# Attention's turns pipelined over four, with the norm's tail between the products of the first unit

**Profiler page.** The page is one execution under the profiler, slowest core; times in us unless marked ns, Lnnn a source line. Parts: engine busy times, 40 slices in busy tenths (PEclk is TensorE's granted clock), DMA queues, the critical chain, the costliest instruction groups (busy, mean ns, idle before and its releaser), DMA issues.

```text
span 2011.9 us, 25866 instructions
## 1 busy us (share of the span) xinstructions
PE 1980.5 (98%) x10204; PEld 1784.4 (89%) x10204; DVE 805.1 (40%) x1390; ACT 821.3 (41%) x1414; POOL 1147.0 (57%) x858
## 2 busy tenths in 40 slices
PE   7899999999999999999999999999999999999999
PEld 6788988988888989889888988989888998889888
DVE  4755556555264323334333332233432333223332
ACT  5734444444433343334433334333443334333342
POOL 2336466466456655666556655666556665566553
PEclk9999999999999999999999999999999999999999
DMA  9512222222122222222232222222223222222221
GB/s 226 131 42 64 63 63 63 64 63 67 60 63 63 69 78 64 63 64 77 70 95 64 64 83 64 63 63 71 77 63 95 63 79 69 63 63 67 80 64 42
DMA packets 174985, 146.42 MB, mean 73 GB/s; under 512 B 9729, under 2 KB 141841, under 8 KB 174865
## 3 DMA queue, kind: packets, MB, share of 16 engines
q1 hardware_dynamic: 174144, 144.74, 24.4%
q10 hardware_dynamic: 720, 0.03, 0.0%
HBM read 140.01 MB, written 4.72 MB: 72 GB/s over the span
## 4 chain that ended last, share of the span: by engine, by line
PE 96%; DVE 2%; ACT 1%; DMA 0%; issue 0%; ACTq 0%; DVEq 0%
PE ps L969 17%; PE ps L968 17%; PE ps L967 16%; PE ps L946 15%; PE ps L944 14%; PE ps L947 14%; PE ps L868 1%; PE ps L983 1%; PE ps L878 1%; PE ps L975 0%; DMA wg<-in_moe_w_gate 0%; DVE ssq L637 0%; PE ps L860 0%; PE ps L888 0%; PE ps L895 0%
## 5 line engine op out<-in xcount | busy, mean ns | idle before, releaser
L430 POOL TENSOR_TENSOR w1l<-raw,w1h 128x768 fp32r<-128x768 f32 x120 | 222.8, 1857 | 774.4 <-PE ps L947 774.4
L969 PE MATMUL ps<-w2h,hh 128*128 128x512 f32 x1440 | 571.7, 397 | 0.0
L944 PE MATMUL ps<-ring_parts,w1h 128*128 128x384 f32 x1680 | 564.8, 336 | 4.3 <-DVE hh L694 3.9
L968 PE MATMUL ps<-w2l,hh 128*128 128x512 f32 x1440 | 568.7, 395 | 0.0
L947 PE MATMUL ps<-ring_parts,w1l 128*128 128x384 f32 x1680 | 562.7, 335 | 0.0
L967 PE MATMUL ps<-w2h,hh 128*128 128x512 f32 x1440 | 560.4, 389 | 0.0
L542 ACT ACTIVATE hh<-ps 128x384 fp32r<-128x384 f32 x240 | 118.2, 492 | 619.7 <-DVE ps L706 495.0
L944 PEld LDWEIGHTS ps<-ring_parts,w1h 128*128 128x128 f32 x1680 | 316.8, 189 | 34.6 <-issue 4.5
L946 PE MATMUL ps<-x_parts,w1h 128*128 128x384 f32 x960 | 323.9, 337 | 0.0
L969 PEld LDWEIGHTS ps<-w2h,hh 128*128 128x128 f32 x1440 | 269.8, 187 | 57.3
L947 PEld LDWEIGHTS ps<-ring_parts,w1l 128*128 128x128 f32 x1680 | 316.6, 188 | 0.0
(11 more groups left out here) (97 smaller groups left out, 1819.1 us busy)
## 6 DMA issues: line engine op xcount, KB each, us to landing
raw<-in_moe_w SPq DMA_DIRECT2D x384, 256.0 KB, 3.5
raw<-in_moe_w_in SPq DMA_DIRECT2D x48, 256.0 KB, 4.0
raw<-in_moe_w_out SPq DMA_DIRECT2D x48, 256.0 KB, 3.0
qkv<-in_q SPq DMA_DIRECT2D x16, 288.0 KB, 7.3
qkv<-in_k SPq DMA_DIRECT2D x16, 288.0 KB, 7.2
qkv<-in_v SPq DMA_DIRECT2D x16, 288.0 KB, 8.7
out<-acc SPq DMA_DIRECT2D x12, 192.0 KB, 2.5
out<-acc SPq DMA_DIRECT2D x12, 128.0 KB, 2.4
```

Source lines behind the costliest of these rows:

```text
L430: nc.gpsimd.tensor_tensor(w1l[:, u % 2, B22:T1, :].rearrange("p m c -> p (m c)"), r[:, KW:4 * KW], w1h[:, u % 2, B22:T1, :].rearrange("p m ...
L944: nc.tensor.matmul(bank, wh, xh, start=i in (M1, M2, M5) and kt == 0, stop=False, skip_group_check=True)
L968: nc.tensor.matmul(ps[:, t, :], hi, wl, start=False, stop=False)
L969: last = nc.tensor.matmul(ps[:, t, :], lo, wh, start=False, stop=closes_sum(u) and i == 1)
```

**Starting point.**

| what | value |
|---|---|
| median of 3 runs | 2013.97 us (2013.47 to 2015.54) |
| the profiled execution's own time | 2013.75 us |
| its span | 2011.9 us |
| TensorE busy | 1980.5 us, 98% of the span |
| GpSimd busy | 1147.0 us, 57% |
| ScalarE busy | 821.3 us, 41% |
| VectorE busy | 805.1 us, 40% |
| first product of unit 0 | 93.56 us |
| first product of unit 1 | 108.98 us |

**Computes.**

```python
# attention without softmax: q, k, v are (4 batches, 8 heads, 576, 64)
kv = einsum('bhsd,bhse->bhde', k, v)
out = einsum('bhsd,bhde->bhse', q, kv)
out = out / sqrt(mean(out * out, -1) + 1e-6) * g_norm
x = out.transpose(0, 2, 1, 3).reshape(2304, 512)
# MLP, 512 -> 2048 -> 512
h = x @ w_in;  g = max(h, 0) + alpha * min(h, 0);  x = g @ w_out
# eight experts, 512 -> 1024 -> 512 each, dense, weighted by P from 8 rounds of
# row and column normalisation of exp(x @ w_gate)
out = sum over e of P[:, e:e+1] * (relu(x @ w1[e]) @ w2[e])
```

**Change tried.** Attention's turn is cut into pieces that lie up to four turns apart. In turn n TensorE now does the transposes of Q of turn n, three transposes of x of turn n-3, K times V of turn n, the other three transposes of turn n-3, Q times KV of turn n-1 and the spread of turn n. The squares, sums, root, reciprocal and `xs` of turn n-2 are made in turn n; x is taken out in halves. The copy `os` is gone: VectorE multiplies the product in PSUM by the reciprocal directly, and the product alternates between banks 0, 1 and 2, 3. The spread moves to the free half of bank 6, x's transposes to bank 7 (banks 4 and 5 for the last three turns).

After turn 15 there is no drain: Q times KV of turn 15 runs behind M2 of unit 0, x of turn 14 is transposed behind M6 and x of turn 15 behind M3, and the ScalarE and VectorE work that belongs to them is put into `step(0)`.

TensorE no longer waits for `small_in` before the first turn: alpha is transposed in turn 2. ScalarE begins with a root of a constant.

The first factors: the sums S1 to S4 of stage 0 go to GpSimd (after unit 0's weights), the high parts are made in turns 11 to 15, the low parts in turns 13 to 15 and, S4 and A22, in unit 0. The high parts of unit 1's first weights go from GpSimd to ScalarE, in `step(0)`. SyncE loads the weights of unit 0 after the loads of turn 5 (before: after turn 7's), and those of unit 1 after all of attention's.

The core of the diff:

```diff
+        places = [hh_at + BUFFER * n for n in range(4)] + [hh_at + 4 * BUFFER + 4096 + BUFFER * n for n in range(2)] \
+            + [ring_at + BUFFER * (STAGE_SLOTS + n) for n in range(2, 8)]
...
-        FIRST_SUMS = {10: S1, 11: S2, 12: S3, 13: S4}
-        FIRST_SPLITS = {11: A11, 12: A12, 13: S2, 14: S1, 15: S3, 16: S4, 17: A22}
-        FIRST_LOWS = {14: (A11, A12), 15: (S2, S1), 16: (S3, S4)}
+        FIRST_SPLITS = {11: (A11,), 12: (A12,), 13: (S2, S1), 14: (S3, S4), 15: (A22,)}
+        FIRST_LOWS = {13: (A11,), 14: (A12, S2), 15: (S1, S3)}
...
                     load_qkv(b, i)
-                if b == 1:
-                    load_weights(0)
-                    load_weights(1)
+                    if (b, i) == (1, 1):
+                        load_weights(0)
+            load_weights(1)
...
+            a11, a12, a21, a22 = blocks(x, 0)
+            pool.wait_ge(x_ready, 2 * (TURNS // 2))
+            nc.gpsimd.tensor_tensor(whole(0, S1), a21, a22, ALU.add).then_inc(xsum, 1)
...
+            sc.wait_ge(const_ready, 8)
+            nc.scalar.activation(unused[:, :], eps[:, :], ACT.Sqrt).then_inc(table_in, 1)
+            for n in range(TURNS):
+                if n >= 2:
+                    squares(n - 2)
+                take_q(n)
+                if n == 2:
...
+                if n >= 3:
+                    take_x(n - 3, 0)
+                if n >= 2:
+                    root(n - 2)
+                take_kv(n)
+                if n >= 3:
+                    take_x(n - 3, 1)
+                for i in FIRST_SPLITS.get(n, ()):
+                    factor_high(0, i)
...
+                if u == 0:
+                    squares(TAIL_X + 1)
+                    take_x(TAIL_X, 0)
+                    take_x(TAIL_X, 1)
                 sc.wait_ge(m_done, PRODUCTS * u + M1 + 1)
                 nc.scalar.activation(m1s[:, :], chain_bank(u), ACT.Copy).then_inc(snap, 1)
+                if u == 0:
+                    root(TAIL_X + 1)
+                    squares(TAIL_X + 2)
...
-                if 1 <= u < UNITS - 1:
+                if u < UNITS - 1:
                     first_high(u + 1)
...
+                if u == 0:
+                    take_x(TAIL_X + 1, 0)
+                    take_x(TAIL_X + 1, 1)
...
-                if 1 <= u < UNITS - 1:
+                if u < UNITS - 1:
                     sums_high(u + 1)
...
+            def norm(n):
+                dve.wait_ge(rms_ready, n + 1)
+                nc.vector.reciprocal(rinv[:, :], rms[:, n % 2]).then_inc(rinv_ready, 1)
+                dve.wait_ge(rinv_ready, n + 1)
+                if n >= 2:
+                    dve.wait_ge(x_turned, 2 * (n - 1))
+                nc.vector.tensor_tensor(
+                    xs[:, n % 2].rearrange("p t h d -> p h t d"),
+                    o_banks(n).rearrange("p h (t d) -> p h t d", d=DH),
+                    rinv[:, :].rearrange("p (h t) -> p h t", h=2).unsqueeze(3).to_broadcast([ROWS, 2, TG, DH]),
+                    ALU.mult).then_inc(xs_ready, 1)
...
-                    side_block(u, C11, M2, m1s[:, :], 1)
+                    if u == 0:
+                        square_sums(TAIL_X + 1)
+                    side_sum(u, C11, M2, m1s[:, :], 1)
+                    if u == 0:
+                        norm(TAIL_X + 1)
+                    side_split(u, C11)
+                    if u == 0:
+                        square_sums(TAIL_X + 2)
+                        factor_low(0, S4)
+                        factor_low(0, A22)
...
                     block_sum(u, 1, M7, chain_bank(u), m5s[:, :], 3, c22[:, :])
+                    if u == 0:
+                        norm(TAIL_X + 2)
...
-            for n in range(TURNS + 1):
-                attention(n)
...
+            for n in range(TURNS):
+                if n >= 2:
+                    square_sums(n - 2)
+                    norm(n - 2)
+                take_kv(n)
...
                 for i in FIRST_LOWS.get(n, ()):
                     factor_low(0, i)
-            factor_low(0, A22)
...
+            pe.wait_ge(const_ready, 2)
+            for n in range(TURNS):
...
+                turn_q(n)
+                if n >= 3:
+                    turn_x(n - 3, 0)
+                if n == 0:
+                    pe.wait_ge(const_ready, 7)
+                multiply_kv(n)
+                if n >= 3:
+                    turn_x(n - 3, 1)
+                if n >= 1:
+                    multiply_q(n - 1)
+                spread_kv(n)
+            turn_x(TAIL_X, 0)
+            turn_x(TAIL_X, 1)
+
+            def behind(i):
+
+                if i == M2:
+                    multiply_q(TURNS - 1)
+                elif i in (M6, M3):
+                    for j in range(2):
+                        turn_x(TAIL_X + (1 if i == M6 else 2), j)
```

More of the change, by code:

```diff
@@ L500, in _, with take_q, take_kv @@
[L500 to L502 removed]
+            def take_q(n):
+                sc.wait_ge(q_turned, n + 1)
+                nc.scalar.activation(qT[:, n % 2, :].rearrange("c (h n) -> c h n", h=2), ps[:, 4:6, 0:HALF],
+                                     ACT.Copy).then_inc(qT_ready, 1)
+            def take_kv(n):
+                sc.wait_ge(kv_done, n + 1)
+                for o in range(2):
+                    r = slice(o * DH, (o + 1) * DH)
+                    last = nc.scalar.activation(
+                        kvp[r, :, :], ps[r, 6, 0:2 * P].rearrange("d (h e) -> d h e", h=2)[:, :, r], ACT.Copy)
+                last.then_inc(kvp_ready, 1)
@@ new lines, in square_sums, with take_kv @@
+            def square_sums(n):
+                dve.wait_ge(sq_ready, n + 1)
+                nc.vector.reduce_sum(ssq[:, :], sq[:, :, :, :].rearrange("p h t d -> p (h t) d"), AX_X)\
+                    .then_inc(ssq_ready, 1)
+            def take_kv(n):
+                dve.wait_ge(kv_spread, n + 1)
+                for o in range(2):
+                    r = slice(o * DH, (o + 1) * DH)
+                    last = nc.vector.tensor_copy(
+                        kvd[r, n % 2, :, r], ps[r, 6, 2 * P:2 * P + 2 * DH].rearrange("d (h e) -> d h e", h=2))
+                last.then_inc(kvd_ready, 1)
@@ L706, in block_sum, with side_sum @@
                 nc.vector.tensor_tensor(dst, bank, add, ALU.add).then_inc(c_done, 1)
-            def side_block(u, j, product, add, kept):
-                n = (C11, C12).index(j)
+            def side_sum(u, j, product, add, kept):
                 at = 0 if j == C11 else 2
@@ new lines, in turn_q @@
+            def turn_q(n):
+                b, i = divmod(n, HEAD_PAIRS)
+                qq = qkv[i][0].rearrange("p h (s o) d -> p h s (o d)", o=2)
+                pe.wait_ge(q_in[i], 16 * (b + 1))
+                if n >= 1:
+                    pe.wait_ge(qT_ready, n)
+                for h in range(2):
+                    for t in range(TG // 2):
+                        last = nc.tensor.transpose(ps[:, 4 + h, t * ROWS:(t + 1) * ROWS], qq[:, h, t, :],
+                                                   ident[0:ROWS, 0:ROWS])
+                last.then_inc(q_turned, 1)
@@ new lines, in multiply_kv @@
+            def multiply_kv(n):
+                b, i = divmod(n, HEAD_PAIRS)
+                kk, vv = (z.rearrange("p h (s o) d -> p h s (o d)", o=2) for z in qkv[i][1:])
+                pe.wait_ge(kv_in[i], 32 * (b + 1))
+                if n >= 1:
+                    pe.wait_ge(kvd_ready, n)
+                for h in range(2):
+                    for t in range(TG // 2):
+                        last = nc.tensor.matmul(ps[:, 6, h * P:(h + 1) * P], kk[:, h, t, :], vv[:, h, t, :],
+                                                start=t == 0, stop=t == TG // 2 - 1)
+                last.then_inc(kv_done, 1)
@@ new lines, in multiply_q, with turn_x @@
+                last.then_inc(o_done, 1)
+            def turn_x(n, j):
+                pe.wait_ge(xs_ready, n + 1)
+                if n < TAIL_X:
+                    pe.wait_ge(x_ready, 2 * n + j)
+                else:
+                    pe.wait_ge(qT_ready, TURNS)
+                    if n > TAIL_X:
+                        pe.wait_ge(x_ready, 2 * (n - 1) + j + 1)
+                for t in range(TG // 2):
+                    last = nc.tensor.transpose(x_bank(n, j)[:, t * ROWS:(t + 1) * ROWS], xs[:, n % 2, TG // 2 * j + t].rearrange("p h d -> p (h d)"),
+                                               ident[0:ROWS, 0:ROWS])
+                last.then_inc(x_turned, 1)
```

249 lines of the change are left out of this document (103 added, 146 removed).

**After the run.** New time over old: 0.9939, so faster.

The changed kernel takes 2001.41 us (median of 4 runs, 2001.21 to 2002.02), the kernel before 2013.72 beside it (4 runs, 2013.12 to 2015.54): ratio 0.9939, interval 0.9927 to 0.9951. Forecast were 1998.4 us in a range of 1994.0 to 2003.5. The profiled execution took 2002.02 us with a span of 2000.2; against 2013.75 and 2011.9 that is 11.7 us less, where the forecast had 15.35.

What follows compares the result with a forecast made beforehand. TensorE alone bounds the kernel from unit 1's first product, at 108.98 us, so only that moment matters. 6.6 + 1.2 + 2.7 + 7.35 - 2.5 = 15.35 us off 2013.75 gives 1998.4 us, range 1994.0 to 2003.5.

Steps and rivals of the forecast that it cites:

- D: Turn 15 to unit 0's start: 12.95 us before, norm's tail moved into unit 0; gain 7.35 us, between 6.5 and 8.
- A: Start: K times V of turn 0 at 6.4 us instead of 13.03; gain 6.6 us, between 5.5 and 7.3.
- B: Turn 2: wait for `kvp` and transposes of x go, a small alpha transpose comes; gain 1.2 us.
- C: Turns 3 to 14: 52.24 us become 49.5 at 4.09 us of TensorE work per turn; gain 2.7, between 1.2 and 3.1.
- the kvd link: In each turn, next K times V waits for VectorE to take the spread; taken as 0, at most 0.1 x 12.
- rival 2: ScalarE and VectorE bound the turns, 0.4 to 0.7 us in each of 12: 2003.5 to 2006.5 us; chance 0.15.
- `xs` from PSUM: Norm's multiplication in the turns reads PSUM: 0.95 to 1.14 us, taken as 1.0; the lock with GpSimd goes.
- E: Unit 0: 15.42 us become 17.9, with one long GpSimd subtraction locking VectorE's sums; loss 2.5 us.
- Rival 1: In unit 0 VectorE gets the lock or the two miss each other: E 15.5, time 1996.0 us; chance 0.27.
- Rival 3: q, k, v arrive late at 216 GB/s, turn 6 waits about 2.5 us, no turn catches up: 2001 us; chance 0.06.
- Rival 4: Slower than before: steady units wait for late low parts of weights; at 0.2 us each 2022 us; chance 0.03.
- 5: No change seen: steady units lose about 0.13 us each, or the gain is refilled in unit 0; chance 0.02.

Runs made afterwards that it cites:

- e4: Changed kernel, but SyncE issues the loads of turns 1 to 3 only when k and v of turn 0 are in; 2001.06 us, ratio 0.9939.
- e3: Changed kernel, but ScalarE issues the four small loads (gain, alpha, gate weights) only when k and v of turn 0 are in; 2001.78 us.
- e1: Changed kernel, but GpSimd again makes the high parts of unit 1's first weights, before unit 0; 2001.25 us, ratio 0.9938.
- e2: Changed kernel, but the spread goes into the product's banks, so K times V needn't wait for `kvd`; 2000.48 us, ratio 0.9935.
- e12: Changed kernel with the old start: TensorE waits for `small_in` and transposes alpha before turn 0, no early table load; 2006.90 us, ratio 0.9972.
- e5: Changed kernel, but ScalarE copies the product to `os` in turns up to 12 and `xs` reads it from SBUF; 2004.79 us, ratio 0.9951.
- e6: e1 with unit 1's weights loaded after turn 9's loads and their parts made by GpSimd before the sums; 1997.91 us, ratio 0.9919.
- e8: e6 plus stage 0's seven low parts on GpSimd, e2's spread, e4's hold, stage 1's S1 sum behind C12, last norm before C22's sum; 1994.13 us.
- e11: e8 without e4's hold, unit 1's weights loaded behind turn 11's loads, stage 1's S1 sum behind C21; 1991.86 us, ratio 0.9899.
- e9: e8 without e4's hold and with stage 1's S1 sum behind C21; 1992.65 us, ratio 0.9903.

**Why the prediction was right, and where it was off.**

The mechanism of each part was as forecast, except that TensorE's clock had no term at the start and in unit 1. The largest gain is D, 7.2 of 12.55 us, and the loss in unit 0 came where the forecast had it. The sizes:

- **A**, 1.5 us too much. 0.2 of it is the start before, 12.82 and not 13.03. The step that failed is "930 KB, so v is in at about 5.8": it took the queues' bytes for turn 0's alone. Over 7.6 us they moved 172 GB/s, 1.31 MB, where turn 0 needs 0.885. e4 shows the share of the next turns' loads: without them K times V starts at 6.63, near the 6.4 of the forecast. e3 shows that the four small loads, 24 KB, matter too: without them it starts at 6.92. No kernel leaves out both. With the same loads it starts at 7.87 in e1 and 8.02 in e2, so v's arrival isn't fixed either. The whole start is worth 4.1 us (spans) to 5.5 us (medians) against e12.
- **B**, 0.8 too much. Both terms went as said (no wait for `kvp`, a small transpose of 0.21), but the end of turn 1 and turn 2's first part are still at half speed: the transposes of Q take 0.86 us (18.91 to 19.77) where the kernel before has 0.50 (23.25 to 23.75), and the spread before them 0.3 us more. The forecast had no term for the clock at the start.
- **C**, right by two errors against each other. The spread was priced at 0.42 from the earlier trace rows and costs 0.23, so TensorE's work in a turn is 3.9 and not 4.09; and the kvd link, priced at 0 (at most 0.1 in each turn), costs 0.19. e2 removes it and gets 3.90. This is the weaker end of rival 2: the link is tight, but it costs 2.3 us in all and not 5 to 8. The rest of C, 0.4 us, is turn 14, as large as the forecast had it.
- **`xs` from PSUM**: 0.95, the lower bound, where 1.0 was taken. e5 gives its worth, 3.4 to 3.6 us, in two parts that it doesn't price apart: the lock, and ScalarE's copy, which makes 4.36 us of a turn. The forecast had the second as room on ScalarE and not as a price.
- **D** within 0.15 us.
- **E** came out at 18.01 against 17.9 by luck, of two terms both off by about one, in opposite directions: the lock cost 3.9 us instead of 0.4 + 2.4, and the rest of the unit was 14.1 (14.04 in e6) instead of 15.1. The rule that was taken, that the two engines take turns, holds; it was applied once where it holds for every instruction of both queues. With the long subtraction the waits of VectorE are 1.2, 2.2 and 0.5. M5 began 3.8 us behind M2 (84.56) instead of 4.4, and what follows took 7.9 us without the lock instead of 8.6, while M1 and M2 took 2.3 and not 2.1. That VectorE starts each instruction some 0.08 us before the one ahead is over (87.28 against 85.19 + 2.16), which the forecast didn't count, fits the two shorter stretches; no run tests it.
- **The term that was missing**: unit 1 starts cold, 0.85 us between the marker and the end, 0.73 of them before its first product with the second weights. Behind unit 0's last wait of 4.71 us the clock is down, behind 1.60 (e6) it isn't, and the forecast stopped at unit 1's first product.

*Rival 1* (VectorE gets the lock) is refuted by the rows of unit 0 and by e1. The Trainium skill ("SBUF — State Buffer", "Who interferes with whom") has the two lock each other out, with an instruction of at most one SBUF input exempt; the rows agree on both (2.16, 3.12 and 1.48 us against 0.95, and `xs` from PSUM at 0.95). The prediction read that section as leaving open who is next. The Trainium skill says there that issue order decides who blocks, and the rows agree: GpSimd's long subtraction begins at 86.50, ahead of A22's at 87.28, and A22's ahead of GpSimd's next at 89.72, and they are served in this order. With an instruction always ready in both queues this gives strict turns, so the section speaks against rival 1.

*Rival 3* (late q, k, v) did not happen at 4.13 us per turn: there is no wait of TensorE for a DMA after turn 0. At 3.90 it does in e8. *Rival 4* and *5*: the steady units are unchanged (1900.8 and 1900.7 us from unit 1 on), and after unit 0 no product waits for `b_lo` or `t_lo`.

What stays open: GpSimd's first low part in unit 0, from 84.17 on, took 2.37 us where the earlier trace rows has 1.84, although VectorE's first instruction with two SBUF inputs began only at 85.19 and ended behind it; no row gives a reason. The differences among e8 to e11 are smaller than the runs can tell. And what sets the length of TensorE's slow stretches, at the start and in unit 1, is not known.

**What to carry to other kernels.**

When work is moved from one engine's idle stretch into a stage where VectorE and GpSimd both read SBUF, price every instruction of both queues there, in order, and not one collision; and when a collision is moved (e1), look where it lands before counting a gain. The place that costs nothing is beside instructions that read PSUM (e6). A stage that is made shorter should be checked against the next limit at its new length: at 4.13 us per turn the loads were hidden, at 3.90 they were not. A forecast of a start should count the loads that share the queues with the first one, small ones too, and one that ends at a marker should ask in what state of the clock the marker is passed.

**What the runs showed of the hardware that was not expected.**

- VectorE's instructions with two SBUF inputs and GpSimd's subtractions alternate strictly when both queues are full: in unit 0 of the changed kernel and in turn 15 of e1 neither engine had two of them in a row. A 0.95 us sum costs 2.16 to 3.12 us so, and GpSimd's too are longer (3.07 where the earlier trace rows has 2.35).
- TensorE's slow stretch at the start has no fixed length, and a later start doesn't set it. From K times V of turn 0 to that of turn 2, the first at full speed, it is 12.08 us in the changed kernel (turn 0's at 7.69), 11.05 in e12 (at 13.00) and 9.90 in e9, which starts at 7.72. The granted clock's column reads 1.00 for this stretch; the durations show it.
- A VectorE multiplication of 96 x 768 elements costs 0.95 us with its big input in PSUM or in SBUF.
